# Exponentials one step further ahead, float32 routing factors, later weights, and three w_in slots ahead

### Which function is being tuned?

```python
def _attn_ref(q, k, v):              # B, H, S, D = 2, 8, 768, 64
    block, window = (32, 16)
    nb = S // block
    k_sum = k.reshape(B, H, nb, block, D).max(axis=3)
    v_sum = v.reshape(B, H, nb, block, D).mean(axis=3)
    scores_l = scale * np.matmul(q, k.transpose(0, 1, 3, 2))
    mask_l = np.abs(pos[:, None] - pos[None, :]) < window
    scores_s = scale * np.einsum('bhsd,bhnd->bhsn', q, k_sum) + np.log(block)
    scores_all = np.concatenate([np.where(mask_l, scores_l, -1e9), scores_s], axis=-1)
    a = softmax(scores_all)
    return np.matmul(a, np.concatenate([v, v_sum], axis=2))

def _moe_ref(x, w_skip, w_gate, w1, w2):   # N, D, E, F = 1536, 512, 8, 1024
    out = x.copy()
    do_compute = x @ w_skip > 0
    xc = x[do_compute]
    logits = xc @ w_gate
    e_idx = np.argmax(logits, axis=1)
    gate_w = softmax(logits)[np.arange(len(xc)), e_idx]
    for e in range(E):
        mask = e_idx == e
        y[mask] = gate_w[mask, None] * (np.maximum(xc[mask] @ w1[e], 0.0) @ w2[e])
    out[do_compute] = xc + y
    return out

def _moe2_ref(x, w_in, w_out):             # 512 -> 2048 -> 512
    h = x @ w_in
    return (h * np.cos(h)) @ w_out
```

### What was edited?

- Attention: ScalarE does the exponentials of step s before it copies the transposed probabilities of step s-3 (it was the other way round), and prob has four buffers for three. The first queries are queued by SyncE, and the zero rows are stored later.
- Routing: tile_values and gate_tile_values are float32, one factor each, where they were two and three bfloat16 parts; slot_one_hot is float32 too. GpSimd makes the first half of tile_values and ScalarE the second. The transposition of tile 0 stands ahead of the gate's products, and the weights of expert 3 wait for the second gathered tile.
- Last stage: TensorE's products with w_in run three slots ahead of those with w_out, in three PSUM banks; the second and third groups' x is transposed through one bank for two, and a group's sums are copied out one slot later in the order of ScalarE and VectorE.

The diff, cut to its core:

```diff
@@ attention
-        prob = [at(f"prob{s}", a + (58 + 2 * s) * KB, [P, GT, COLS]) for s in range(3)]
+        prob = [at(f"prob{s}", a + p * KB, [P, GT, COLS]) for s, p in enumerate((58, 60, 62, 9))]
...
                 act.wait_ge(nmin_ready, s + 1)
-                ge(act, pt_ready, s - 2)
+                ge(act, pt_ready, s - 3)
...
-            act.dma_start(qt[0][:, :], qT[0, :, :]).then_inc(q_loaded[0], 16)
...
             for s in range(STEPS):
+                exps(s, s % 2, s % 4)
                 if s >= 3:
                     copy_probT(s - 3, (s - 3) % 2)
-                exps(s, s % 2, s % 3)
                 if s >= 5:
                     copy_xtok(s - 5)
@@ SyncE
             load_k(0)
+            load_q(0)
             load_k(1)
...
-            sp.wait_ge(zeros_ready, 1)
-            sp.dma_start(xd[NTOK:NTOK + P, :], zeros[:, :]).then_inc(zero_stored, 16)
-            sp.dma_start(xd[NTOK + P:NTOK + ZROWS, :], zeros[0:MT, :]).then_inc(zero_stored, 16)
...
                     load_windows(i + 2)
+                if i == 1:
+                    sp.wait_ge(zeros_ready, 1)
+                    sp.dma_start(xd[NTOK:NTOK + P, :], zeros[:, :]).then_inc(zero_stored, 16)
+                    sp.dma_start(xd[NTOK + P:NTOK + ZROWS, :], zeros[0:MT, :]).then_inc(zero_stored, 16)
...
                 if e == 3:
-                    sp.wait_ge(tiles_ready, 1)
+                    sp.wait_ge(tiles_ready, 2)
@@ routing
-        tileval = at("tile_values", b + 11 * KB, [P, NT, 2, TCOL], BF16)
+        tileval = at("tile_values", b + 11 * KB, [P, NT, TCOL])
...
-        gtile = at("gate_tile_values", b + 15 * KB, [P, NT, GPARTS, TCOL], BF16)
+        gtile = at("gate_tile_values", b + 15 * KB, [P, NT, TCOL])
...
-        slot1h = at("slot_one_hot", o + 4000, [P, NT, P], BF16)
+        slot1h = at("slot_one_hot", b + 19 * KB, [P, NT, P])
...
-            g.tensor_tensor(tileval[:, :, 1, :], intile[:, :, :], tnext[:, :].rearrange("p (n o) -> p n o", o=1)
-                            .broadcast_to([P, NT, TCOL]), ALU.mult).then_inc(tileval_pool, 1)
+            g.tensor_tensor(tileval[:, 0:TPB, :], intile[:, 0:TPB, :], tnext[:, 0:TPB].rearrange("p (n o) -> p n o", o=1)
+                            .broadcast_to([P, TPB, TCOL]), ALU.mult).then_inc(tileval_pool, 1)
...
-            sc.activation(tileval[:, :, 0, :], intile[:, :, :], ACT.Copy, scale=pcol[:, :]).then_inc(tileval_act, 1)
+            for t in range(TPB, NT):
+                last = sc.activation(tileval[:, t, :], intile[:, t, :], ACT.Copy, scale=tnext[:, t:t + 1])
+            last.then_inc(tileval_act, 1)
...
             dve.wait_ge(gate_ready, 1)
-            rest = gate
-            for part in range(GPARTS):
...
-            v.tensor_tensor(gtile[:, :, :, :], gparts[:, :, :].rearrange("p t (g o) -> p t g o", o=1).broadcast_to(GP),
-                            intile[:, :, :].rearrange("p t (o k) -> p t o k", o=1).broadcast_to(GP), ALU.mult)\
-                .then_inc(gtile_ready, 1)
+            v.tensor_tensor(gtile[:, :, :], intile[:, :, :], spread(gate[:, :], TILE), ALU.mult).then_inc(gtile_ready, 1)
             keep_x(0)
+            dve.wait_ge(gate_summed, 1)
+            v.tensor_copy(gate4[:, :], gate_ps[:, 0:TCOL]).then_inc(gate4_ready, 1)
             keep_x(1)
...
+            for t in range(NT):
+                if t % TPB == 0:
+                    pe.wait_ge(slot1h_ready, t // TPB + 1)
+                    pe.wait_ge(tileval_act if t else tileval_pool, 1)
+                last = te.matmul(idx_ps[:, 0:TCOL], slot1h[:, t, :], tileval[:, t, :], start=(t == 0), stop=(t == NT - 1))
...
+            transpose_tile(0)
             pe.wait_ge(gtile_ready, 1)
...
-            transpose_tile(0)
@@ last stage, TensorE
-            return bank[q] if g == 0 else bank[6 + q % 2]
+            return bank[q] if g == 0 else bank[7]
...
+            return bank[4 + n % LEAD]
...
-                if t >= TPG + 2:
-                    pe.wait_ge(x2lo_done, t - 1)
+                if t > TPG:
+                    pe.wait_ge(x2lo_done, t)
...
-                primed(pe, hs_done, n - 1)
+                primed(pe, hs_done, max(n - LEAD + 1, 0))
...
-                for f in range(2, FC2 + 2):
+                for f in range(LEAD, FC2 + LEAD):
                     if f < FC2:
                         hidden_slot(g, f)
                     elif ahead:
                         if f == FC2:
                             pe.wait_ge(x2lo_done, TPG * g + 2 * TPG)
                         hidden_slot(g + 1, f - FC2)
-                    out_slot(g, f - 2)
+                    out_slot(g, f - LEAD)
...
-            hidden_slot(0, 0)
-            hidden_slot(0, 1)
+            for f in range(LEAD):
+                hidden_slot(0, f)
@@ last stage, VectorE (ScalarE alike, with banks 0 and 2)
                     if more:
                         reduce(n, f % 2)
+                    if f == 2 and g > 0:
+                        copy_out(g - 1)
                     if f <= FC2 or ahead:
                         g_low(n - 1, (f - 1) % 2)
-                    if f == FC2 + 1:
...
             group(NG - 1, ahead=False)
+            copy_out(NG - 1)
```

More of the change, by code:

```diff
@@ L54 @@
 ZROWS = P + MT
-GPARTS = 3
 SLOTS = 5
@@ L69 @@
 PREP = (3, 6, 9, 12)
+LEAD = 3
 WARM = (3, 32)
@@ L165, in build @@
         intile = at("in_tile", b + 8 * KB, [P, NT, TCOL])
-        tileval = at("tile_values", b + 11 * KB, [P, NT, 2, TCOL], BF16)
+        tileval = at("tile_values", b + 11 * KB, [P, NT, TCOL])
         padrow = at("pad_row", b + 14 * KB, [P, 2, TCOL])
         rowf = at("row_of_slot_f", b + 14 * KB + 512, [P, 2, TCOL])
-        gtile = at("gate_tile_values", b + 15 * KB, [P, NT, GPARTS, TCOL], BF16)
+        gtile = at("gate_tile_values", b + 15 * KB, [P, NT, TCOL])
         zeros = at("zeros", o + 7072, [P, DM])
-        gparts = at("gate_parts", b + 27 * KB + 512, [P, NT, GPARTS], BF16)
-        grest = at("gate_rest", b + 27 * KB + 640, [P, NT])
-        slot1h = at("slot_one_hot", o + 4000, [P, NT, P], BF16)
+        slot1h = at("slot_one_hot", b + 19 * KB, [P, NT, P])
         xg = at("x_sorted", b, [P, CG, P])
@@ L206, in build @@
         count = small("count", [P, P])
-        tnext = small("token_tile_next", [P, NT])
+        tnext = small("token_next", [P, NT])
         pcol, group_col = small("partition", [P, 1]), small("column_group", [P, 1])
@@ L250, in build @@
         idx_summed, pad_ready, rowf_ready = sem("idx_summed"), sem("pad_ready"), sem("rowf_ready")
-        gparts_ready, gtile_ready, gate_summed = sem("gparts_ready"), sem("gtile_ready"), sem("gate_summed")
+        gtile_ready, gate_summed = sem("gtile_ready"), sem("gate_summed")
         read_ready, lists_ready, gate4_ready = sem("read_ready"), sem("lists_ready"), sem("gate4_ready")
@@ L285, in x2_ps, with h2_ps @@
         def x2_ps(g, q):
-            return bank[q] if g == 0 else bank[6 + q % 2]
+            return bank[q] if g == 0 else bank[7]
+        def h2_ps(n):
+            return bank[4 + n % LEAD]
         xrows = xd[0:NTOK, :].rearrange("(t p) f -> t p f", p=P)
@@ L489, in routing_constants @@
                 if s == 16:
-                    chain(g.iota(tnext[:, :].bitcast(I32), [[P, NT]], base=P, channel_multiplier=0))
+                    chain(g.iota(tnext[:, :].bitcast(I32), [[P, NT]], base=P, channel_multiplier=1))
                     chain(g.tensor_copy(tnext[:, :], tnext[:, :].bitcast(I32)))
@@ L512, in routing_constants, with normalise @@
                     g.memset(halfpi[:, :], float(np.pi / 2)).then_inc(consts_ready, 1)
-            def normalise(s, par, p3):
+            def normalise(s, par, p4):
                 pool.wait_ge(rinv_ready, s + 1)
-                pr = prob[p3][:, :, :]
+                pr = prob[p4][:, :, :]
                 g.tensor_tensor(pr, pr, rinv[:, par, :].rearrange("p (t o) -> p t o", o=1)
@@ L522, in _ @@
                     make_keys(s + GPP)
-                normalise(s, s % 2, s % 3)
+                normalise(s, s % 2, s % 4)
                 if s < 3:
@@ L594, in _, with exps @@
             sc = nc.scalar
-            def exps(s, par, p3):
+            def exps(s, par, p4):
                 act.wait_ge(nmin_ready, s + 1)
-                ge(act, pt_ready, s - 2)
+                ge(act, pt_ready, s - 3)
                 ge(act, rinv_ready, s - 1)
                 for t in range(GT):
-                    last = sc.activation(prob[p3][:, t, :], nsc[par][:, t, :], ACT.Exp, bias=nmin[:, par, t:t + 1],
+                    last = sc.activation(prob[p4][:, t, :], nsc[par][:, t, :], ACT.Exp, bias=nmin[:, par, t:t + 1],
                                          scale=-1.0, accum_out=dsum[:, par, t:t + 1])
@@ L726, in turns @@
                 primed(act, glo_done, n - 1)
-                sc.activation(tb[p][:, :], bank[4 + p][:, :], ACT.Identity, bias=quarter[:, :],
+                sc.activation(tb[p][:, :], h2_ps(n)[:, :], ACT.Identity, bias=quarter[:, :],
```

(35 more changed lines are left out.)

### What does the profiler show before the change?

One profiled execution on the slowest core, in us unless ns is written; L12 is line 12 of the kernel. 1 busy time (PEld: TensorE's weight loads), 2 busy tenths in 40 slices (PEclk: granted clock), 3 DMA queues, 4 the chain that ended last, 5 costly groups with the idle time before them and its releaser, 6 DMA issues.

```text
span 485.8 us, 13409 instructions
## 1 busy us (share of the span) xinstructions
PE 440.4 (91%) x5251; PEld 364.0 (75%) x5251; DVE 289.5 (60%) x776; ACT 233.2 (48%) x584; POOL 105.1 (22%) x171
## 2 busy tenths in 40 slices
PE   4898997367999979788999999999999999999996
PEld 3576775356888868766887888888888888888884
DVE  4976984831112112367987876766666667666654
ACT  6776884112333323456665545544345453444442
POOL 6875881253343433330000000000000000000000
PEclk9998999679999999899999999999999999999999
DMA  8999797979993499560000000220000001000002
GB/s 254 229 271 259 227 357 266 373 286 395 355 337 147 153 404 372 208 199 0 1 1 1 0 1 1 98 76 0 2 0 0 1 22 66 0 1 1 0 1 86
DMA packets 31773, 66.25 MB, mean 136 GB/s; under 512 B 4208, under 2 KB 14704, under 8 KB 31728
## 3 DMA queue, kind: packets, MB, share of 16 engines
q1 hardware_dynamic: 29008, 61.30, 37.0%
q0 software_dynamic: 1472, 3.02, 1.8%
q10 hardware_dynamic: 1248, 1.31, 0.8%
HBM read 57.69 MB, written 7.93 MB: 135 GB/s over the span
## 4 chain that ended last, share of the span: by engine, by line
PE 51%; DVE 3%; DMA 1%; ACT 1%; issue 1%; SPq 0%; ACTq 0%; DVEq 0%; POOLq 0%
PE bank L1262 17%; PE bank L1264 17%; PE bank L1263 17%; DMA x_tile<-x_rows 1%; PE bank L1377 1%; DVE reduced L1087 1%; DVE reduced L1090 1%; ACT h_copy L730 1%; DMA x_rows<-y_out,rows_to_store 1%; DVE reduced L1093 0%; ACT turns L727 0%; DVE x2T L1071 0%; DVE gT_lo L1102 0%; DVE wout_lo L1057 0%; ACT turns L734 0%
## 5 line engine op out<-in xcount | busy, mean ns | idle before, releaser
L1262 PE MATMUL bank<-wout_hi,gT_hi 128*128 128x512 f32 x192 | 75.1, 391 | 3.4 <-DVE gT_lo L1102 2.9
L1262 PE MATMUL bank<-x2T,win_hi 128*128 128x512 f32 x192 | 75.6, 394 | 1.6 <-DVE x2T L1071 1.6
L1264 PE MATMUL bank<-x2T,win_lo 128*128 128x512 f32 x192 | 74.8, 390 | 0.0
L1263 PE MATMUL bank<-x2T,win_hi 128*128 128x512 f32 x192 | 74.7, 389 | 0.0
L1264 PE MATMUL bank<-wout_hi,gT_lo 128*128 128x512 f32 x192 | 74.7, 389 | 0.0
L1263 PE MATMUL bank<-wout_lo,gT_hi 128*128 128x512 f32 x192 | 74.7, 389 | 0.0
L734 ACT ACTIVATE turns<-reduced,half_pi 128x512 f32<-128x512 f32 x48 | 34.8, 724 | 71.8 <-DVE reduced L1093 71.8
L727 ACT ACTIVATE turns<-bank,quarter 128x512 f32<-128x512 f32 x48 | 33.0, 688 | 62.0 <-PE bank L1264 62.0
L1083 DVE TENSOR_SCALAR turns<-turns 128x512 f32<-128x512 f32 x48 | 20.5, 426 | 56.1 <-ACT turns L727 55.9
L1332 PE MATMUL bank<-w_slot,hidden_T 128*32 128x128 f32 x1152 | 44.3, 284 | 5.8 <-issue 4.9
L1313 PE MATMUL bank<-w_slot,xT_tile 128*32 128x128 f32 x1152 | 43.2, 276 | 4.0 <-issue 3.4
(11 more groups left out here) (175 smaller groups left out, 738.3 us busy)
## 6 DMA issues: line engine op xcount, KB each, us to landing
w_slot<-weights SPq DMA_DIRECT2D x80, 512.0 KB, 6.6
k_padded<-k_T SPq DMA_DIRECT2D x8, 384.0 KB, 7.1
v_window<-v_pairs SPq DMA_DIRECT2D x8, 384.0 KB, 5.5
out<-out_stage SPq DMA_DIRECT2D x12, 256.0 KB, 2.1
q_heads<-q_T SPq DMA_DIRECT2D x7, 384.0 KB, 8.4
x_tile<-x_rows SPq DMA_DIRECT2D x10, 256.0 KB, 3.5
x_rows<-x_tok SPq DMA_DIRECT2D x1, 1536.0 KB, 8.7
v_window<-v_pairs SPq DMA_DIRECT2D x16, 88.0 KB, 6.0
```

The source lines that it names most:

```text
L1262: te.matmul(out_ap, a[0], b[0], start=start, stop=False)
L1263: te.matmul(out_ap, a[0], b[1], start=False, stop=False)
L1264: return te.matmul(out_ap, a[1], b[0], start=False, stop=stop)
```

### How fast was the old version?

| | |
|---|---|
| median of three runs | 486.26 us |
| profiled execution | 487.58 us |
| its span | 485.8 us |
| TensorE busy | 440.4 us (91%) |
| VectorE busy | 289.5 us (60%) |
| ScalarE busy | 233.2 us (48%) |
| GpSimd busy | 105.1 us (22%) |
| bytes moved by DMA | 66.25 MB |

### What was expected?

Three stages had different limits, with TensorE setting the time in the last; gains of 2.5 + 0.5 + 1.5 + 0.3 = 4.8 us gave 481.5 us, range 477.5 to 486.5.

### Did it help?

The edit cost 2.6% of the run time.

The kernel became slower: 500.19 us in the median of ten runs (497.01 to 505.76) against 487.02 us for the kernel before in the same comparison. The ratio of times is 1.0259, with a 95% interval of 1.0223 to 1.0295. The forecast was 481.5 us.

A forecast was written before the change was run, and what follows sets the result against it.

The forecast's parts named there:

- cost a little more: Routing: float32 products cost slightly more, against time freed in slot_one_hot by halving GpSimd's work; 0.5 us net gain.
- the routing's forecast: Routing, path to the gathers: slot_one_hot, 2.94 us beside GpSimd's tile_values work, gets faster; 0.5 us net gain.
- Off the path: Routing: the gate's three bfloat16 parts go, said to lie off the path to the gathers; no separate size given.
- a gain of 0.3 us from ScalarE's new order: Attention: exponentials ahead of the copy fill ScalarE's idle time, not TensorE's; 0.3 us gained at the drain.
- the way to the other side: Attention: copy behind four exponentials; 0.4 us TensorE wait in each of 24 steps loses 9.6 us, giving 491 us.
- queueing the weights of expert 3 one gather later: Routing to experts: later weights no longer delay tile 1, which kept TensorE waiting 2.48 us; 1.5 us gain.
- a third slot of w_in products ahead: Last stage: 12 more products between g and its use remove most of 3.4 us of TensorE waits; 2.5 us gain.
- The sum of the forecast: Whole kernel: 2.5 + 0.5 + 1.5 + 0.3 = 4.8 us gained, so 481.5 us.

### Why was the prediction wrong?

**Main cause.** The routing's small products on TensorE moved from bfloat16 to float32, on the path between the ranking and the first expert tile. With everything else of the change in place and the routing put back to bfloat16, the kernel took 487.20 us; with it, 500.19 us. The forecast said that float32 products "cost a little more" and put the routing at a gain of 0.5 us; with this part alone the kernel lost 9.3 us (3.5 to 11.9 by the interval). The products for the row numbers took 5.34 us in place of 1.46, both at the granted clock of 0.50. Twelve products in place of 24 saved nothing, since each float32 product shows as two rows with two weight loads: 24 loads either way, 332 ns each in float32 against 122 ns in bfloat16. TensorE had waited 5.2 us before them, for tile_values; with TensorE filled by unused products up to them the clock was 1.00, and the same 24 rows took 2.8 us.

The Trainium skill, TensorE: Matmul & The Clock Gate, section Weight-path perf modes, says that the fast weight load is on when 128 weights of a type other than FP32 are loaded. The loads here, 122 against 332 ns at one clock, agree. The section What's actually happening of the same page says that the throttled clock is the default and activity releases it; the clock of 0.50 behind the wait and of 1.00 behind filled time agrees.

The other half of the routing's forecast was that VectorE would finish slot_one_hot sooner beside less work of GpSimd. It did, by 0.57 us (2.94 to 2.37), but TensorE's first row-number product waited for tile_values and began 6.1 us after one_hot (6.0 before), so this brought nothing forward.

**"Off the path."** The forecast counted the gate's factors as off the path because the gathers don't need them. TensorE takes its work in order, and the gate's products stand ahead of the first expert product. They did so before the change too: tile 0 was there at 99.47 us, and the gate's products ran from 99.61 to 100.65 us. In float32 they took 3.92 us in the changed kernel and 5.37 us with the routing's part alone, in place of those 1.04. Part of that is the clock: the bfloat16 ones ran at 1.00, and took 1.86 us where they fell on 0.50, the clock of the 5.37 us. Placing the transposition of tile 0 ahead of them doesn't help, as the expert's products still come behind.

**Attention.** The forecast took a gain of 0.3 us from ScalarE's new order, since ScalarE had idle time and TensorE hardly any, and named the copy behind four exponentials as the way to the other side, at 9.6 us. That is what happened, at a smaller price: the new order alone made the kernel 5.3 us slower (492.68 against 487.40 us), and TensorE's waits for the copied probabilities between 20 and 84 us rose from 2.1 to 9.0 us. ScalarE's idle time was not slack to be filled. It ended at an input of TensorE's next product, and the new order puts ScalarE's wait for neg_max and four exponentials in front of that copy.

**Tile 1.** The forecast gave 1.5 us to queueing the weights of expert 3 one gather later, since they delayed the second gathered tile, tile 1. The mechanism was right and mis-sized: with SyncE's part of the change alone (these weights later, the first queries and the zero rows in another order) the kernel gained 4.1 us (2.4 to 8.4 by the interval) and tile 1 came 2.93 us earlier. What failed is the sum. The gain needs a TensorE that is ready for tile 1 at once. With the routing in float32 tile 1 was there at 101.87 us and TensorE began on the experts only at 106.44 us, even without the later weights. So this term, counted as additive, had nothing left to gain in the whole change, as far as the traces show.

**Last stage.** 2.5 us forecast for a third slot of w_in products ahead, 2.4 us measured for this part alone, and 2.3 us between the two traces (273.2 to 270.9 us). The waits for gT_lo and wout_lo, 3.4 us, went away as described. A new one of 1.5 us for the low part of w_in, which the forecast did not have, took some of that back, while TensorE's busy time in the stage fell by 0.7 us (266.5 to 265.8). So the mechanism was right, and that the size fits so closely is in part luck.

**What stays open.** The sum of the forecast was -4.8 us. The parts alone measured +5.3, +9.3, -2.4 and -4.1 us, and the lost gain of the later weights brings their +8.1 us near the measured +13.2. The traces place only part of the 13.0 us that the float32 routing costs beside the other parts. 5.5 us lie between one_hot and the first expert product (20.7 against 15.2 us) and 2.0 us from there to the first output of an expert tile. The end of attention lies between 84.05 and 86.33 us in the four traces with the old order of ScalarE and between 88.36 and 92.11 us in the four with the new one, so a profile alone can't place 2 to 4 us. The experts' stretch, from the first expert product to the first w_in product, takes 107.3 us in the changed kernel without float32 routing and 113.0 us with it, but it varies between 107.3 and 114.5 us over all traces. The three longest (113.0, 114.3 and 114.5 us, one of them with the old routing) had a mean granted clock of 0.94 to 0.96, the three shortest (107.3, 107.4 and 107.7 us) 0.98. TensorE was busy 98.7 to 101.7 us in the former and 95.6 to 96.7 us in the latter, so part of it goes with a lower clock. What set the clock there was not tested.

### What carries over to other kernels?

Count TensorE's small products by their weight loads, their type and the clock they will find, not by their number: here two bfloat16 parts were far cheaper than one float32 factor (1.46 against 5.34 us), and a wait just before them doubled the float32 price. Idle time of an engine is slack only if nothing downstream waits for what the engine does next; moving other work in front of a copy that feeds TensorE turns that idle time into TensorE's. Measure the parts of a combined change one by one and in company: a gain behind a wait is lost when another part makes the waiting engine late.

### What was not expected of the hardware?

A float32 product of a 128x128 stationary operand (the one that is loaded as weights) with 56 columns appears as two matmul rows with two weight loads, and costs about 0.44 us at the clock of 0.50 (5.34 us for 12), against 0.06 us for a bfloat16 one of the same shape at the same clock (1.46 us for 24). With 128 columns in place of 56 a float32 product took hardly longer, 0.46 us (4.17 us for 9).

VectorE, in contrast, was not slower in writing float32: slot_one_hot took 2.37 us in float32 and 2.94 us in bfloat16, the latter beside a longer run of GpSimd (1.96 against 1.39 us), so which of the two differences helped isn't separated here.

Weight transfers of 512 KB each, queued from 99.22 us on, when the first tile's gather was in and the second's was being issued (97.95 to 100.37 us), came with a second tile at 104.75 us; with the weights held until it was in, it came at 101.82 us, although the gather itself is small. Where the weights were queued at 100.52 us, behind a second gather issued from 99.25 to 100.20 us, that tile was there at 101.87 us without being held up. In these three traces the tile came late only where the weights were queued before the gather's issue had ended.
